# A short token tile's product in two passes for each chunk, with the splits and additions around it moved between engines

### Which function is being tuned?

```python
attn = softmax(where(mask, q @ k.T / 8, -1e9))        # 4 heads local, 4 strided
x = (attn @ v)                                        # B, 576, 512
h = gelu(x @ w_in)                                    # 512 -> 1024
u, v = h[..., :512], h[..., 512:]
v_n = (v - mean(v)) / sqrt(var(v) + 1e-6) * g_ln
v_s = einsum('ts,bsd->btd', w_sg, v_n) + b_sg         # over the 576 tokens
x = x + (u * v_s) @ w_out
xn = (x - mean(x)) / sqrt(var(x) + 1e-6) * g_ln2
out = x + relu(xn @ w_ch1) @ w_ch2
```

### What was edited?

- The operand of the last 64 tokens is copied by GpSimd into one tile of 128 columns for each chunk, the rounded part in columns 0 to 63 and the remainder in 64 to 127 (`place_short`). It lies in the memory of the last tile of `vn_hi`. Two matmuls, with `win_hi` and `win_lo`, take the place of three.
- The two halves of the sum then stand in different partitions. ScalarE copies the second half out, VectorE adds the first to it, and ScalarE applies gelu twice, for each half of the partitions (`gelu_short`, `add_short`). This product now has all four terms, the remainder times the remainder too.
- VectorE makes the remainder of the last v tile, and of batch 0's third chunk of x; ScalarE rounds all of the u half of `w_in`.
- GpSimd takes the remainders of the output weights in the attention steps, and the additions of one statistic in batches 1 and 2.
- ScalarE's squares stand behind the gelus of v. In the last period the v normalisation stands ahead of the splits of the first weights, and the second half of one normalisation is made chunk by chunk between the output additions.
- The first hidden store is issued between two loads of weights.

```diff
@@ -73,8 +73,9 @@
 NGELU = NS + 2 * GC
 NMIX = 2 * GC
 NOUT = 2 * KC
-SOLO_SPLIT = {5: (0,), 7: (1,), 8: (2,), 10: (3,), 11: (4,), 12: (5,)}
-SOLO_WIN_ACT = 2
+SOLO_SPLIT = {5: (0,), 7: (1,), 8: (2,), 10: (3,)}
+SOLO_ROUND = {2 * PER_PAIR: 0, 3 * PER_PAIR: 1, 4 * PER_PAIR: 2}
+SOLO_WIN_ACT = {12: (0, 1), 14: (2, 3)}
 WIN_HALVES = (slice(GATE, 2 * GATE), slice(0, GATE))
 EARLY = 4
 NQ_FIRST, NK_FIRST = 2 * QB, 2 * QB + STRIDE
@@ -205,8 +206,8 @@
         probsT = sb("probsT", [P, 2, 4 * P], F32, phase_a)
         win_hi = sb("win_hi", [P, KC, 2 * GATE], F32R, phase_a)
         win_lo = sb("win_lo", [P, KC, 2 * GATE], F32R, phase_a)
-        xop_hi = sb("xop_hi", [P, KC, S], F32R, phase_a)
-        xop_lo = sb("xop_lo", [P, KC, S], F32R, phase_a)
+        xop = sb("xop", [P, 2, KC, S], F32R, phase_a)
+        xop_hi, xop_lo = xop[:, 0, :, :], xop[:, 1, :, :]
         wsg_hi = sb("wsg_hi", [P, NS, S], F32R, phase_a)
         wsg_lo = sb("wsg_lo", [P, NS - 1, S], F32R, phase_a)
 
@@ -217,6 +218,7 @@
             gv = sb("gv", [P, NS, GATE], F32, unsplit)
         vn_lo = sb("vn_lo", [P, NS, GATE], F32R, phase_a)
         vn_hi = sb("vn_hi", [P, NS, GATE], F32R, phase_a)
+        xshort = vn_hi[:, NS - 1, :].rearrange("p (k i t) -> p k i t", k=KC, i=2)
         mask_b = sb("mask_b", [P, 3, P], BF16, phase_a)
         bias_bc = sb("bias_bc", [P, S], F32, phase_a)
         wout_hi = sb("wout_hi", [P, GC, DM], F32R, phase_a)
@@ -311,9 +313,10 @@
         pT_ready, pT_copied = sem("pT_ready"), sem("pT_copied")
         pv_ready = sem("pv_ready")
         x_act, x_dve = sem("x_act"), sem("x_dve")
-        x_hi, x_lo = sem("x_hi"), sem("x_lo")
+        x_hi, x_lo, x_short = sem("x_hi"), sem("x_lo"), sem("x_short")
         group_ready = sem("group_ready")
         gelu_done = sem("gelu_done")
+        short_copied, short_added, short_doubled = sem("short_copied"), sem("short_added"), sem("short_doubled")
         bn_done, aggr_done = sem("bn_done"), sem("aggr_done")
         eps_done, rstd_done = sem("eps_done"), sem("rstd_done")
         vn_done = sem("vn_done")
@@ -858,6 +865,16 @@
                 settle(pool)
                 pool.tensor_tensor(xop_lo[:, pair, :], res_at(b, pair, 0, S), xop_hi[:, pair, :].bitcast(F32),
                                    ALU.subtract).then_inc(x_lo, 1)
+                if b == 0:
+                    place_short(b, pair)
+
+            def place_short(b, pair):
+
+                pool.wait_ge(x_lo, b * PAIRS + (pair + 1))
+                if b >= 1:
+                    pool.wait_ge(group_ready, (b - 1) * len(GROUPS) + NGELU + NMIX)
+                pool.tensor_copy(xshort[:, pair, :, :],
+                                 xop[:, :, pair, S - LAST:S]).then_inc(x_short, 1)
 
             def root_v(b, s):
 
@@ -923,9 +940,8 @@
 
             def split_all_v(b):
                 root_v(b, 0)
-                for s in range(NS):
-                    if s + 1 < NS:
-                        root_v(b, s + 1)
+                for s in range(NS - 1):
+                    root_v(b, s + 1)
                     split_v(b, s)
 
             def norm_constants():
@@ -939,16 +955,19 @@
                 if b == 1:
                     norm_constants()
                 split_all_v(b)
-                if first:
-                    for c in range(GC):
-                        split_wout(c)
+                if b >= 1:
+                    sum_chunks(pool, 4 * (b - 1) + 3)
                 for t in range(QUAD_STEPS):
                     if 1 <= t <= NMIX // 2:
                         split_gated(b, 2 * t - 1)
+                    if first and t < GC:
+                        split_wout(t)
                     if t < NMIX // 2:
                         split_gated(b, 2 * t)
                     if t in QUAD_X and QUAD_X[t] < PAIRS - 1:
                         split_x(b + 1, QUAD_X[t])
+                    for pair in {4: (0, 1), 6: (2,), 7: (3,)}.get(t, ()):
+                        place_short(b + 1, pair)
                     if b >= 1 and t == 2:
                         store_variance(b - 1)
                     if b >= 1 and t == 3:
@@ -977,10 +996,9 @@
             split_win(0, 2)
             split_x(0, 1)
             split_win(0, 3)
-            split_win(1, 0)
-            split_x(0, 2)
-            pool.wait_ge(x_lo, PAIRS)
-            for c in range(1, KC):
+            place_short(0, PAIRS - 2)
+            place_short(0, PAIRS - 1)
+            for c in range(KC):
                 split_win(1, c)
             period(0, first=True)
             for b in range(1, B - 1):
@@ -1073,12 +1091,19 @@
                 act.activation(win_hi[:, c, WIN_HALVES[1]], win_raw[1][:, c, :], ACT.Copy).then_inc(win_hi_ready, 1)
 
             def gelu_v(b, s):
+                if s < NS - 1:
+                    act.wait_ge(group_ready, b * len(GROUPS) + (s + 1))
+                    act.activation(gv[:, s, :], bank[GROUP_BANK[s]], ACT.Gelu_apprx_tanh).then_inc(gelu_done, 1)
+                    return
                 act.wait_ge(group_ready, b * len(GROUPS) + (s + 1))
-
-                for rows in (slice(0, P),) if s < NS - 1 else (slice(0, LAST), slice(LAST, P)):
-                    last = act.activation(gv[rows, s, :], bank[GROUP_BANK[s]][0:rows.stop - rows.start, :],
-                                          ACT.Gelu_apprx_tanh)
-                last.then_inc(gelu_done, 1)
+                act.activation(gv[0:LAST, s, :], bank[GROUP_BANK[s]][LAST:P, :], ACT.Copy).then_inc(short_copied, 1)
+
+            def gelu_short(b):
+                s = NS - 1
+                act.wait_ge(short_added, b + 1)
+                act.activation(gv[LAST:P, s, :], gv[0:LAST, s, :], ACT.Gelu_apprx_tanh).then_inc(short_doubled, 1)
+                act.wait_ge(short_doubled, b + 1)
+                act.activation(gv[0:LAST, s, :], gv[0:LAST, s, :], ACT.Gelu_apprx_tanh).then_inc(gelu_done, 1)
 
             def gelu_u(b, g):
                 _, c, h = GROUPS[g]
@@ -1156,14 +1181,14 @@
                 if last:
                     for g in range(2):
                         first_high(g)
-                if norm and not last:
-                    for h in range(2):
-                        squares(n, h)
                 for s in range(NS):
                     gelu_v(b, s)
+                    if norm and not last and s >= NS - 2:
+                        squares(n, s - NS + 2)
                     if first and s >= NS - 2:
                         split_wsg(2 * s - 2 * NS + 4)
                         split_wsg(2 * s - 2 * NS + 5)
+                gelu_short(b)
                 for g in range(NS, NGELU):
                     gelu_u(b, g)
                     if first and g == NS:
@@ -1219,8 +1244,8 @@
                     exps(0, s)
                 if s >= SOLO_LAG and s % 2 == SOLO_LAG % 2:
                     copy_x(0, s - SOLO_LAG, quad=False)
-            for c in range(SOLO_WIN_ACT, KC):
-                round_win(c)
+                for c in SOLO_WIN_ACT.get(s, ()):
+                    round_win(c)
             period(0, first=True)
             for b in range(1, B - 1):
                 period(b)
@@ -1369,12 +1394,23 @@
                 settle(dve)
                 dve.bn_aggr(mean_var[:, s, :], bn6[:, s, :]).then_inc(aggr_done, 1)
 
+            def add_short(b):
+
+                x = gv[0:LAST, NS - 1, :]
+                dve.wait_ge(short_copied, b + 1)
+                dve.tensor_tensor(x, bank[GROUP_BANK[NS - 1]][0:LAST, :], x, ALU.add).then_inc(short_added, 1)
+
             def v_norm(b, s):
                 dve.wait_ge(rstd_done, b * NS + (s + 1))
                 dve.tensor_scalar(gv[:, s, :], gv[:, s, :], mean_var[:, s, 0:1],
                                   rstd_v[:, s:s + 1], ALU.subtract, ALU.mult).then_inc(vn_done, 1)
                 dve.wait_ge(vn_done, b * NS + (s + 1))
                 dve.tensor_copy(vn_hi[:, s, :], gv[:, s, :]).then_inc(vnh_ready, 1)
+
+            def split_last_v(b):
+                dve.wait_ge(vnh_ready, (b + 1) * NS)
+                dve.tensor_tensor(vn_lo[:, NS - 1, :], gv[:, NS - 1, :], vn_hi[:, NS - 1, :].bitcast(F32),
+                                  ALU.subtract).then_inc(vnl_ready, 1)
 
             def gate(b, i):
                 g = NGELU + i
@@ -1415,10 +1451,13 @@
                 dve.wait_ge(sq_done, (2 * n + h + 1) * KC)
                 wait_past(dve, xn_done, 2 * n + h)
                 for c in range(KC):
-                    part = half_at(n, h)[:, c, :]
-                    last = dve.scalar_tensor_tensor(out=part, in0=part, scalar=g2c[:, c:c + 1], in1=rstd_at(n, h),
-                                                    op0=ALU.mult, op1=ALU.mult)
+                    last = normalise_chunk(n, h, c)
                 last.then_inc(xn_done, 1)
+
+            def normalise_chunk(n, h, c):
+                part = half_at(n, h)[:, c, :]
+                return dve.scalar_tensor_tensor(out=part, in0=part, scalar=g2c[:, c:c + 1], in1=rstd_at(n, h),
```

(43 more changed lines are left out.)

### What did one profiled run look like?

How to read it: one execution, slowest core, us unless ns; L and a number is a source line. 1 busy time by engine, 2 the same in 40 slices (tenths; PEclk the granted TensorE clock), 3 DMA queues, 4 the chain that set the end, 5 groups by cost and what they waited for, 6 DMA issues and landing times.

```text
span 665.5 us, 14064 instructions
## 1 busy us (share of the span) xinstructions
PE 657.1 (99%) x5159; PEld 624.1 (94%) x5159; DVE 528.3 (79%) x1163; ACT 356.2 (54%) x897; POOL 248.0 (37%) x258
## 2 busy tenths in 40 slices
PE   8999999999999999999999999999999999999998
PEld 4679998999889998999999999999999999999998
DVE  5957865888679868998786885696999899898883
ACT  6856874488347854344563363345694344444440
POOL 0467340625153437468536356323001512113021
PEclk9989999999999999999999999999999999999999
DMA  8660006100440052118453677859961826518301
GB/s 296 258 240 4 1 2 242 73 0 3 147 184 1 2 160 75 56 48 291 139 170 116 190 241 248 306 180 355 318 201 45 320 82 239 172 43 297 90 19 53
DMA packets 49939, 98.25 MB, mean 148 GB/s; under 512 B 4688, under 2 KB 33232, under 8 KB 47312
## 3 DMA queue, kind: packets, MB, share of 16 engines
q1 hardware_dynamic: 49024, 96.05, 42.3%
q0 software_dynamic: 704, 1.21, 0.9%
q10 hardware_dynamic: 144, 0.11, 0.1%
HBM read 64.83 MB, written 32.52 MB: 146 GB/s over the span
## 4 chain that ended last, share of the span: by engine, by line
PE 95%; DVE 2%; issue 2%; ACT 1%; POOL 0%; DVEq 0%; POOLq 0%; ACTq 0%
PE pair L1914 17%; PE pair L1916 17%; PE pair L1915 17%; PE pair L1705 11%; PE pair L1706 10%; PE pair L1707 10%; PE pair L1729 4%; PE pair L1762 3%; PE pair L1744 3%; DVE stage L1559 1%; PE pair L1713 1%; PE pair L1825 1%; PE pair L1826 1%; DVE probs L1330 0%; ACT probs L1039 0%
## 5 line engine op out<-in xcount | busy, mean ns | idle before, releaser
L1914 PE MATMUL pair<-xf_hi,w_hi 128*128 128x288 f32 x896 | 265.5, 296 | 0.2
L1915 PE MATMUL pair<-xf_lo,w_hi 128*128 128x288 f32 x896 | 264.3, 295 | 0.0
L1916 PE MATMUL pair<-xf_hi,w_lo 128*128 128x288 f32 x896 | 263.4, 294 | 0.0
L1914 PEld LDWEIGHTS pair<-xf_hi,w_hi 128*128 128x128 f32 x896 | 167.9, 187 | 1.0 <-ACT rstd L1116 0.7
L1916 PEld LDWEIGHTS pair<-xf_hi,w_lo 128*128 128x128 f32 x896 | 168.7, 188 | 0.0
L1915 PEld LDWEIGHTS pair<-xf_lo,w_hi 128*128 128x128 f32 x896 | 168.2, 188 | 0.0
L1144 ACT ACTIVATE xf_hi<-res 128x576 fp32r<-128x576 f32 x140 | 93.9, 682 | 89.3 <-PE pair L1916 67.1
L1559 DVE TENSOR_TENSOR stage<-pair,stage 128x576 f32<-128x576 f32 x136 | 100.7, 753 | 40.9 <-PE pair L1916 29.7
L570 DVE TENSOR_TENSOR xf_lo<-res,xf_hi 128x576 fp32r<-128x576 f32 x140 | 109.6, 793 | 14.0 <-ACT xf_hi L1144 13.5
L1025 POOL TENSOR_TENSOR xr<-xr,stage 128x576 f32<-128x576 f32 x16 | 33.6, 2102 | 164.7 <-DVE stage L1559 164.6
L1236 ACT ACTIVATE stage<-stage 128x576 f32<-128x576 f32 x64 | 43.5, 683 | 80.2 <-DVE stage L1559 80.2
(11 more groups left out here) (135 smaller groups left out, 1288.5 us busy)
## 6 DMA issues: line engine op xcount, KB each, us to landing
hid_scratch<-stage SPq DMA_DIRECT2D x64, 288.0 KB, 3.4
res<-hid_scratch SPq DMA_DIRECT2D x16, 1152.0 KB, 7.0
w_raw<-w_ff_dram SPq DMA_DIRECT2D x16, 512.0 KB, 4.0
v_sb<-vW_dram SPq DMA_DIRECT2D x16, 384.0 KB, 7.1
xr<-x_scratch SPq DMA_DIRECT2D x16, 288.0 KB, 2.9
k_sb<-kT_dram SPq DMA_DIRECT2D x15, 304.0 KB, 6.6
q_sb<-qT_dram SPq DMA_DIRECT2D x15, 288.0 KB, 6.3
out_dram<-xr SPq DMA_DIRECT2D x15, 288.0 KB, 3.2
```

Source lines behind the costliest of these rows:

```text
L1914: pe.matmul(dst, wh, xh, start=(start and x == 0), stop=False)
L1915: pe.matmul(dst, wh, xl, start=False, stop=False)
L1916: last = pe.matmul(dst, wl, xh, start=False, stop=(stop and x == n - 1))
```

### How long did it take before?

| | before |
|---|---|
| median of 3 executions | 666.06 us (666.05 to 667.74) |
| the profiled execution | 667.28 us, span 665.5 us |
| TensorE busy | 657.1 us (99%) |
| TensorE weight loads | 624.1 us (94%) |
| VectorE busy | 528.3 us (79%) |
| ScalarE busy | 356.2 us (54%) |
| GpSimd busy | 248.0 us (37%) |
| chain that ended last | TensorE 95%, VectorE 2%, issue 2%, ScalarE 1% |

### What did the forecast say?

TensorE was taken to bound the kernel almost everywhere, busy for 657.1 of 665.5 us. 666.1 - 3.6 (matmuls removed) - 0.8 (earlier operand) - 0.6 (clock) = 661.1 us, range 659.3 to 663.2.

### Faster or slower?

Run time stayed within half a per cent, down by 0.49%.

The changed kernel takes 662.45 us (median of 6, 662.28 to 663.36) and the kernel before, measured beside it, 665.73 us (median of 6). The ratio is 0.9951 with a 95% interval of 0.9936 to 0.9966: 3.3 us less, where 5.0 were forecast. The forecast started from 666.1 us, the median of the first three of these six executions of the kernel before.

The account below looks back on a forecast made before the run.

Parts of the forecast that it names:

- the spacing of the matmuls taken out: Last 64 tokens of the v projection: four fewer matmuls in each of four batches, 16 x 0.228 = 3.6 us gained.
- The step that failed: Work moved between VectorE and GpSimd was taken to lie beside TensorE's queue; nothing was counted for it.
- the longer chain of the last token tile: Before mixing: a copy, an addition and a second dependent gelu, about 1.3 us more, expected to fit in free time.
- The strongest way to the other side: Longer chain overruns its 2.7 us by 1 us or more in each batch; about 668 us; slower given 0.03.
- the loss of clock: Feared with TensorE's pauses before mixing: its clock also lost for some microseconds.
- The 2.7 us of slack: Batch 1: free time between the last vn_lo, ended at 129.92, and mixing, begun at 132.65.
- The start of batch 0: Third chunk's remainder on VectorE instead of GpSimd: operand about 0.8 us sooner, 0.8 us gained, plus 0.6 for the clock.
- The 0.6 us for the low clock: Batch 0 after the pause: part counted of the 8 x 0.2 = 1.6 us half clock costs, if the clock stays up.

### Why was the prediction right, and where it was not?

- The direction and the bulk were right: TensorE's queue sets the time, and the time falls by the spacing of the matmuls taken out. Twelve matmuls of 512 columns for the last 64 tokens took 2.76 us, eight take 1.81. Between the mixing of batch 0 and that of batch 3 the changed kernel needs 209.0 us, and the same kernel with three passes put back 211.9: 0.95 us for each of three batches. The forecast had 0.91.
- **The main cause of the 3.3 us gained:** this saving of about 0.95 us in batches 1, 2 and 3, together 2.85 us. With the three passes and the old two gelus put back, and the rest of the change kept, the kernel took 665.26 us (ratio to before 0.9981); with two passes it took 662.45 (ratio 0.9951).
- The step that failed was to count nothing for work moved between VectorE and GpSimd beside the longer chain of the last token tile. In batch 0 TensorE began the u products 1.39 us sooner than in a full-clock execution of the kernel before (44.08 against 45.47), and the mixing 0.10 us later (59.42 against 59.32), after a new wait of 1.42 us for VectorE. About 1.4 us of the forecast gain ended there.
- What used up the slack of batch 0 can be followed at VectorE's last remainder for the mixing. It ended 2.39 us ahead of the mixing before the change. With only the start of the change (VectorE subtracts for the third chunk of x, GpSimd makes all four remainders of the u half) it ended 0.88 us ahead, with all of the change but the two passes and their added sum 0.15 us ahead. Then the passes brought TensorE about 0.9 us sooner, VectorE got the added sum (0.68 us), and the slack became the wait. VectorE also makes a remainder of v (0.69) that GpSimd made before.
- A part of the wait was the overlap with GpSimd: the cast of the last v tile took 1.41 us instead of 0.43 beside GpSimd's subtraction for the output weights. With that subtraction one attention step later the cast took 0.43 us again, mixing came about 1.0 us sooner beyond what that run was ahead already, and the kernel took 661.25 us. The overlap itself is not new: in the kernel before, VectorE's last remainder took 1.74 us beside a subtraction of GpSimd and 0.76 after the change. The slack of 2.4 us hid it.
- The strongest way to the other side, that the chain overruns its slack in every batch, came true in batch 0 alone, and without the loss of clock that was feared with it: no execution of the changed kernel lists a mean clock under 1.000. The 2.7 us of slack had been read in batch 1, where 2.4 are left after the change. Batch 0 had nearly as much before (2.4), but there the moved work falls on it: VectorE also makes the remainders of the mixing weights, five subtractions of about 0.75 us, and stood still for 1.96 us (0.24 before) until GpSimd, which now makes all four remainders of the u half in one stretch (5.04 us), computed the first root. That slack had to be read by itself.
- The start of batch 0 was right in its mechanism and size for the pause: the subtraction on VectorE took it away, and the start alone brought the next products 0.76 us forward (forecast 0.8) and the kernel to 665.22 us against 666.38. In the whole change this gain stands ahead of the wait before mixing and is swallowed by it.
- The 0.6 us for the low clock came near the right size by luck. They were read from one execution, where eight matmuls started 0.43 us apart after the pause, as a part of 1.6 us that the forecast took to be there. Of 41 executions of the kernel before, 12 list the lower mean clock (0.997) and have a median of 668.08 us, the other 29 have 665.66. All 41 have 666.38, so the low clock is worth 0.7 us in that median, as a loss in fewer than a third of the executions. Of the 2.4 us between the two groups, the profiles show 1.6 in the eight matmuls and 0.7 in the first microseconds, ahead of the pause, where the change does nothing. The lower clock was in none of the 36 executions listed of the kernels without the pause. How often it was in the six executions of before that gave 665.73 us is not known, and that median lies near the 665.66.
- The sum, then: 3 x 0.95 for the later batches, and little from batch 0, is 2.9 us of the 3.3 measured. In batch 0 the changed kernel's profile was 0.36 us late before the third chunk (35.63 against 35.27 for the attention product just ahead of it) and 0.10 late at the mixing, so about 0.3 us are left of the gains there. What still differs is smaller than what the medians scatter by. The profiled execution after shows besides two waits of 0.57 and 0.15 us in the feed-forward block, where the profiles of before have none, but it was the longest of its six (span 661.6, the others 660.4 to 661.2), and the profiles of two other kernels here have such waits at other places.

### What carries over to other kernels?

A matmul taken out of a queue that is 99% busy is worth its spacing, but only up to the next point where the queue waits for another engine. That slack has to be read in each batch by itself, in the first above all, where setup work shares the engines. When work is moved to GpSimd, see which VectorE instructions of a critical chain will run beside it. A clock drop seen in one profile is a chance, not a certain cost: look at the clocks of several executions before it goes into a sum.

### What did the hardware show that was not expected?

Two VectorE instructions that started during a GpSimd subtraction of two tiles ended 0.29 us after it had ended. After the change GpSimd's ended at 57.52 us (56.04 + 1.48) and the cast at 57.81; the one ahead of it ended at 56.08 (54.66 + 1.42), and VectorE's scaling, 0.55 us elsewhere, at 56.37. The Trainium skill (SBUF — State Buffer, in "SBUF: two separate sides") says that VectorE and GpSimd share one pair of ports as an exclusive lock, which the first to start holds for its whole instruction, and that VectorE takes it in a two-port performance mode or with two inputs in SBUF. The trace agrees for these two: both wait out the whole subtraction. `bn_stats` does not: it took 0.69 us at 52.28, while GpSimd subtracted from 52.09 to 53.51.

It goes the other way too. In the full-clock profile of the kernel before, GpSimd's subtraction that began at 54.56 us took 1.74 us instead of 1.29, beside one of VectorE that ended at 55.15; VectorE's next one then took 1.74 us instead of 0.76 and ended 0.63 us after GpSimd's.

The same pause of 0.93 or 0.94 us was followed by half clock (the 1.2 of the two levels 1.2 and 2.4 GHz, granted 0.50 in the window from 38 to 40 us) in one profile and by full clock in the other, though TensorE had been busy for nearly the same time around both, 2.78 and 2.79 of the 4 us from 34 to 38. The Trainium skill (TensorE: Matmul & The Clock Gate, "What's actually happening") has the clock set by a monitor of the array's recent activity that does not start with the kernel. A drop in 12 of 41 executions of the same kernel is in line with that; no run here shows the monitor itself.
